# Products with v and scores of two pairs of heads in one run on TensorE, from the third tile on

## What was changed

The scores and v products of pairs 2i and 2i+1 get the same place from pair 8 on for v products, and from pair 10 on for scores. The transpositions get four lags ahead of that place (`LAGS`), the work on scores four distances of 0.6 group behind theirs (`APART`). The odd pair's products with v go to `p_in`, the transpositions' bank, and `probs` waits until that bank has been read. Some places of ScalarE's and VectorE's work for the next stage move too.

```diff
--- before.py
+++ after.py
@@ -160,7 +160,7 @@
 AROUND = {
     "SP": {"k": ("score", -5.0), "q": ("score", -5.05), "v": ("values", -5.0)},
     "PE": {"score": ("score", 0.01), "probs": ("probs", 0.0), "values": ("values", 0.0)},
-    "ACT": {"exp": ("score", 0.4), "safe": ("score", 1.0), "p": ("probs", 0.2), "x_hi": ("values", 0.3)},
+    "ACT": {"exp": ("score", 0.4), "safe": ("score", 0.45), "p": ("probs", 0.2), "x_hi": ("values", 0.3)},
     "DVE": {"max": ("score", -0.2), "invert": ("score", 0.9), "x_lo": ("values", 0.5)},
     "POOL": {"norm": ("score", 1.0)},
 }
@@ -168,15 +168,18 @@
 END = LAYER1_AT[PLAIN]
 AHEAD = {
     "SP": {"s_in0": END - 11.9, "s_in1": END - 5.9},
-    "ACT": {"xs_hi0": END - 8.75, "xs_hi1": END - 8.7, "xs_hi4": END - 8.3, "s_hi0": END - 7.8, "xs_hi2": END - 4.6,
+    "ACT": {"xs_hi0": END - 8.3, "xs_hi1": END - 8.25, "xs_hi4": END - 8.2, "s_hi0": END - 7.8, "xs_hi2": END - 4.6,
             "xs_hi3": END - 4.5, "xs_hi5": END - 3.8, "xs_hi6": END - 3.6},
-    "DVE": {"t_of0": END - 8.8, "xs_lo0": END - 8.4, "xs_lo1": END - 8.0, "xs_lo4": END - 7.7, "s_loa0": END - 6.8,
+    "DVE": {"t_of0": END - 8.8, "xs_lo0": END - 7.85, "xs_lo1": END - 7.3, "xs_lo4": END - 6.8, "s_loa0": END - 6.5,
             "t_of1": END - 5.1, "t_of2": END - 4.8, "t_of3": END - 4.7, "xs_lo2": END - 3.8, "xs_lo3": END - 3.7,
             "xs_lo5": END - 2.8, "xs_lo6": END - 1.8},
     "POOL": {"s_sum0": END - 9.7, "s_los0": END - 7.5, "s_sum1": END - 0.9},
 }
 
 STEP_APART = 0.8
+TWICE = 2 * PAIRS
+APART = 0.6
+LAGS = (3.5, 2.8, 2.1, 1.3)
 OF_PAIRS = ("k", "q", "score", "values", "x_hi", "x_lo")
 GROUP_AT = {"PE": 0.5, "ACT": 1.05, "DVE": 1.05}
 
@@ -190,15 +193,17 @@
         first, last = SPREAD
         return first + (GROUPS * GROUP[0] - last - first) * u / (PAIRS - 1)
     first, last = LAYER1_AT[1] + REST[0], LAYER1_AT[PLAIN] - REST[1]
-    return first + (last - first) * (n - 2 * PAIRS) / (ALL_PAIRS - 2 * PAIRS - 1)
+    return first + (last - first) * (n - n % 2 + 1 - TWICE) / (ALL_PAIRS - TWICE - 1)
 
 
 def place(kind, i, near):
 
     n, part = (i, 0) if kind in OF_PAIRS else (PAIR_OF[i], STEP[i][2])
     if near == "score":
-        return spot(n - LEAD[n // PAIRS]) + STEP_APART * part
-    return spot(n) - (LAG[n // PAIRS][part] if near == "probs" else 0)
+        return spot(n - LEAD[n // PAIRS]) + (0 if kind in OF_PAIRS else APART * (2 * (n % 2) + part) if n >= TWICE + 2 else STEP_APART * part)
+    if near == "probs":
+        return spot(n) - (LAGS[2 * (n % 2) + part] if n >= TWICE else LAG[n // PAIRS][part])
+    return spot(n)
 
 
 def words_of(text):
@@ -418,6 +423,10 @@
 
         return slice(i * D, (i + 1) * D)
 
+    def o_of(n):
+
+        return p_in if n >= TWICE and n % 2 else o_ps
+
     def x_block(k, tile):
         return x_raw[:, tile, 2 * k:2 * k + 2, :]
 
@@ -618,9 +627,18 @@
                                    start=True, stop=True, skip_group_check=True)
             mm.then_inc(scored, 1)
 
+        def values_free(before):
+
+            if before < PAIRS * PLAIN:
+                after(pe, x_lo, before + 1)
+            else:
+                pe.wait_ge(x_hi, before + 1)
+
         def probs(s):
             pe.wait_ge(normed, s + 1)
             after(pe, p_copied, s)
+            if PAIR_OF[s] >= TWICE + 2:
+                values_free(PAIR_OF[s] // 2 * 2 - 1)
             for i in range(NB):
                 mm = pe.transpose(p_in[:, i * P:(i + 1) * P], prob[:, s % PROBS, i, :], ident[:, :])
             mm.then_inc(p_turned, 1)
@@ -630,17 +648,17 @@
             for s in range(first, end):
                 pe.wait_ge(v_in[s % V_BUFS], 16 * (s // V_BUFS + 1))
             pe.wait_ge(p_copied, end)
-            if n <= PAIRS * PLAIN:
-                after(pe, x_lo, n)
+            if n < TWICE + 2:
+                after(pe, x_lo, min(n, TWICE))
             else:
-                pe.wait_ge(x_hi, n)
+                values_free(n - 2)
             for s in range(first, end):
                 for b in range(NB):
 
                     for h in range(2):
                         to = ((s - first) * NB + b) * BLK
                         at = (b // 2 * 2 + h) * P + b % 2 * BLK
-                        mm = pe.matmul(o_ps[half_of(h), to:to + BLK], v2[:, s % V_BUFS, b, half_of(h)],
+                        mm = pe.matmul(o_of(n)[half_of(h), to:to + BLK], v2[:, s % V_BUFS, b, half_of(h)],
                                        pT[:, s % PROBS, at:at + BLK], start=True, stop=True, skip_group_check=True)
             mm.then_inc(valued, 1)
 
@@ -830,7 +848,7 @@
             act.wait_ge(valued, n + 1)
             a, u = divmod(n, PAIRS)
             to = x_of(n, 0) if a < PLAIN else x_raw[:, a - PLAIN, u, :]
-            act.activation(to, o_ps[:, 0:TOKENS[a]], ACT.Copy).then_inc(x_hi, 1)
+            act.activation(to, o_of(n)[:, 0:TOKENS[a]], ACT.Copy).then_inc(x_hi, 1)
 
         def layer1(t, gr):
             bank, cols, done = acc_of(t, gr)
@@ -1098,7 +1116,7 @@
 
         def x_lo_of(n):
             dve.wait_ge(x_hi, n + 1)
-            lo(x_of(n, 1), o_ps[:, 0:TOKENS[n // PAIRS]], x_of(n, 0)).then_inc(x_lo, 1)
+            lo(x_of(n, 1), o_of(n)[:, 0:TOKENS[n // PAIRS]], x_of(n, 0)).then_inc(x_lo, 1)
 
         def weights_lo(n, kc):
             dve.wait_ge(w_hi[KC * n + kc], 1)
```

## The program it belongs to

```python
scores = scale * np.matmul(q, k.transpose(0, 1, 3, 2))   # q, k, v: (4, 8, 576, 64)
scores = np.where((rel >= 0) & (rel < 64), scores, -1e9)
attn = softmax(scores)                                     # max taken off, sum + 1e-9
x = np.matmul(attn, v)            # as (2304, 512)
h = np.maximum(np.maximum(x @ w1, x @ w2), x @ w3)         # 512 -> 768
y = h @ w_out                                              # 768 -> 512
z = y @ moe2_w_in                                          # 512 -> 2048
z = np.where(z >= 1, z, np.where(z <= -1, 0, (z + 1) ** 2 / 4))
out = z @ moe2_w_out                                       # 2048 -> 512
```

## Baseline

| | |
|---|---|
| time, median of 3 (lowest to highest) | 735.06 us (734.7 to 735.08) |
| profiled execution, its own time | 734.79 us |
| span of its trace | 733.0 us |
| TensorE busy | 724.9 us, 99% |
| TensorE weight loads busy | 642.7 us |
| ScalarE, VectorE, GpSimd busy | 364.5, 344.7, 359.8 us |
| chain that ended last, TensorE's share | 96% |
| granted TensorE clock | 1.00 of full speed |

### One profiled run, no edit

How to read it: one execution, slowest core, us unless ns; L and a number is a source line. 1 busy time by engine, 2 the same in 40 slices (tenths; PEclk the granted TensorE clock), 3 DMA queues, 4 the chain that set the end, 5 groups by cost and what they waited for, 6 DMA issues and landing times.

```text
span 733.0 us, 12837 instructions
## 1 busy us (share of the span) xinstructions
PE 724.9 (99%) x4652; PEld 642.7 (88%) x4652; DVE 344.7 (47%) x799; ACT 364.5 (50%) x849; POOL 359.8 (49%) x294
## 2 busy tenths in 40 slices
PE   8999999999999999999999999999999999999998
PEld 6898888888788889999998899988999988998986
DVE  5643234227654545623256334645454452366324
ACT  6875545654344443643445634564554364355332
POOL 4641222135566631763187832767774375268221
PEclk9999999999999999999999999999999999999999
DMA  9853323111221210110011110021110004001302
GB/s 339 303 201 112 96 91 119 58 59 59 87 57 58 58 58 1 58 57 0 1 58 57 45 44 1 1 86 54 62 58 0 2 1 172 2 0 59 115 1 87
DMA packets 28793, 50.91 MB, mean 69 GB/s; under 512 B 2368, under 2 KB 8384, under 8 KB 28736
## 3 DMA queue, kind: packets, MB, share of 16 engines
q1 hardware_dynamic: 28304, 49.69, 20.2%
q10 hardware_dynamic: 432, 0.46, 0.2%
HBM read 42.27 MB, written 7.86 MB: 68 GB/s over the span
## 4 chain that ended last, share of the span: by engine, by line
PE 96%; DVE 2%; DMA 1%; POOL 1%; issue 0%; ACTq 0%; ACT 0%; DVEq 0%
PE wide L790 27%; PE bank L770 24%; PE wide L671 15%; PE wide L743 10%; PE wide L720 8%; PE bank L720 3%; PE bank L643 3%; PE wide L616 2%; PE bank L625 2%; PE wide L656 1%; DMA q<-q_dram 1%; POOL prob L1349 1%; DVE part_in L1290 0%; DVE xs L1074 0%; DVE h L1111 0%; DVE prob L1087 0%
## 5 line engine op out<-in xcount | busy, mean ns | idle before, releaser
L790 PE MATMUL wide<-w4s,gT 128*128 128x512 f32 x864 | 205.6, 392 | 0.0
L1341 POOL TENSOR_TENSOR gT<-g,gT 128x384 fp32r<-128x384 f32 x96 | 111.4, 1170 | 175.0 <-ACT gT L807 175.0
L790 PEld LDWEIGHTS wide<-w4s,gT 128*128 128x128 f32 x864 | 161.4, 188 | 32.0 <-POOL gT L1341 0.5
L770 PE MATMUL bank<-yT,w3s 128*128 128x384 f32 x1008 | 183.6, 336 | 0.0
L770 PEld LDWEIGHTS bank<-yT,w3s 128*128 128x128 f32 x1008 | 177.1, 188 | 4.1 <-DVE g L1282 0.3
L671 PE MATMUL wide<-xT,w 128*128 128x512 f32 (+1 forms) x600 | 131.0, 369 | 0.8 <-DVE h L1111 0.8
L1264 DVE TENSOR_TENSOR pu<-bank,pu 128x384 f32<-128x384 f32 x72 | 40.1, 557 | 174.7 <-PE bank L770 172.8
L671 PEld LDWEIGHTS wide<-xT,w 128*128 128x128 f32 x600 | 99.3, 189 | 19.1 <-DVE h L1111 1.9
L1000 ACT ACTIVATE g_sq<-g_sq,half 128x384 f32<-128x384 f32 x96 | 59.0, 616 | 85.5 <-DVE g_sq L1276 83.5
L1349 POOL TENSOR_TENSOR prob<-prob,row_inv 128x512 f32<-128x512 f32 x36 | 39.1, 1087 | 108.0 <-DVE row_inv L1093 107.8
L743 PE MATMUL wide<-h1s,wo 128*128 x432 | 75.1, 334 | 0.0
(11 more groups left out here) (87 smaller groups left out, 766.1 us busy)
## 6 DMA issues: line engine op xcount, KB each, us to landing
v<-v_dram SPq DMA_DIRECT2D x36, 256.0 KB, 4.1
raw<-w_dram SPq DMA_DIRECT2D x16, 512.0 KB, 3.6
h<-moe_w_dram SPq DMA_DIRECT2D x12, 384.0 KB, 6.3
k<-k_dram SPq DMA_DIRECT2D x16, 288.0 KB, 4.9
s_raw<-moe_w_dram SPq DMA_DIRECT2D x9, 512.0 KB, 3.9
q<-q_dram SPq DMA_DIRECT2D x16, 256.0 KB, 5.0
part_dram<-o_sb SPq DMA_DIRECT2D x12, 256.0 KB, 2.0
part_in<-part_dram SPq DMA_DIRECT2D x2, 1536.0 KB, 7.3
```

The lines of the kernel that those rows point to most:

```text
L770: mm = pe.matmul(bank[:, 0:MTOK], w3s[j % HALF_F][:, wp, W_OF[m], kc * P:(kc + 1) * P], yT[:, m, yp, kc, :], start=(m in (0, 1, 3) and kc ...
L790: mm = pe.matmul(acc4[b], gT[:, k, gp, tb * P:(tb + 1) * P], w4s[pair_f(g) % HALF_F][:, wp, f, :], start=(first and x == 0), stop=(last an ...
L1341: return pool.tensor_tensor(dst, src, high.bitcast(F32), ALU.subtract)
```

## A guess before measuring

The prediction took TensorE to bound the stage and summed 735.1 - 2.7 (merging) + 6 (waits) + 1 (conversions) = 739.4 us. It settled on 738.8 us, range 734.0 to 742.5, with chance 0.73 for slower.

## Timing with the edit

The kernel now needs 0.75% more time.

The changed kernel takes 740.69 us (median of 6, 740.35 to 742.72) where the kernel before takes 735.11 us: a ratio of 1.0075, 95% interval 1.0063 to 1.0086. It is slower by 5.6 us.

A forecast was written before the change was run, and what follows sets the result against it.

The forecast's parts named there:

- Where the transpositions would stand: On TensorE, four transposition runs fall into three gaps between groups, so two stand back to back in each double run.
- The size of one wait: The second adjacent transposition run waits for ScalarE's copy of the shared bank: 1.0 us idle, six times, 6 us.
- The conversions of xs: At the stage's end, three conversions of 1.05 us each stand ahead of a copy in ScalarE's order: 1 us added.
- What merging saves: On TensorE, merged v products and scores save about 0.45 us for each of six double runs, 2.7 us in all.
- The unrounded sum of the forecast: Whole kernel: 739.4 us, before settling on 738.8 us because some of the wait may be smaller.
- The strongest way to the other side: Merged runs save 1 us or more each, copies cost only 0.7 us: about 733.2 us; chance of faster 0.15.

## Afterwards

### Why the forecast held: the direction was right, one term of the sum was half its size

The main cause of the 5.6 us is one wait. From the third tile on the attention of two pairs of heads forms a double run, six in all. In each of them the change puts two transposition runs back to back. Both write the same PSUM bank, and the second has to wait until ScalarE has copied the first. With every other run sent to a second bank, and the order of all engines unchanged, the kernel took 732.59 us against 740.69 us. The waits cost 8.1 us; what is left of the change gains 2.5 us against the kernel before.

**Where the transpositions would stand.** The forecast worked out from the new places, in groups of layer 1 ahead of the products with v, that four transposition runs fall into three gaps, so that two are adjacent in each double run. The trace has exactly that: in the third double run 105.30 and 106.63 us; in the fourth 125.84 is alone and 129.03 and 130.36 are adjacent, and so on.

**The size of one wait.** The forecast put 1.35 us between the two starts, from a copy that begins 0.64 us after the transpositions and takes 0.60 us, and 1.0 us lost, six times. In four double runs the distance is 1.33 to 1.37 us, and the loss against two banks is 0.92 us (20.54 against 19.62 us per double run). In the fifth the distance is 2.04 us, since four exponentials and a sum stand ahead of the copy in ScalarE's order. The forecast had let that copy start at once. All six together, without the conversions, are 6.3 us by the traces against 6 us foreseen. That the total came so close is partly luck: five waits were a little shorter than 1.0 us, and the fifth, not foreseen, was 1.6 us.

**The conversions of xs.** The forecast named three conversions of 1.05 us ahead of one of the copies and gave them 1 us, without a working. They cost 2.0 us: the copy could have started 0.64 us after 170.84, at 171.48 us, and started at 173.50. The distance is 3.33 us there, 1.33 us when they are placed behind the copy, and the kernel then took 738.64 us, 2.05 us less. This term was half its size. (The row that it read shows only conversions from `x_raw`; ahead of the copy stand two of these and one from `h`, 1.04 us long.)

**What merging saves.** The forecast gave 0.45 us for each double run, 2.7 us in all, of which its rows show only 0.08 us (a group before v products lasts 2.93 us, one before a transposition 2.85 us). It is 0.53 us (20.15 to 19.62 us), 3.2 us in all. The v products of a second pair add 0.93 us (2.01 less 1.08) and its scores 0.87 us (1.91 less 1.04), where a run of its own takes 1.08 and 1.04 us: 0.15 and 0.17 us of fixed cost. With only the v products merged 0.16 us came back. Of the rest, 0.12 us is the gap that no longer stands between two groups of layer 1: 24 matmuls in a row take 5.58 us (99.72 to 105.30) where two groups of 2.85 us took 5.70. The last 0.09 us is about what the forecast had read off, one group less that is followed by v products.

**What was left out.** The moved places were taken to cost only through the conversions. Alone, in the kernel before, they cost 0.1 to 1.4 us by the interval. In the changed kernel's own trace TensorE waits 0.7 us for ScalarE's copies in the first 62 us, against 0.2 us before: 0.5 us. And the clock: in the profiled run of the changed kernel TensorE sat idle for 2.73 us up to 174.17 us, and from within the microsecond at 175 us to 179 us its granted clock was 0.50 of full speed, 1.2 GHz instead of 2.4. The twelve matmuls of that stretch took 1.5 us more. Of the six runs this one and one of 741.67 us have a mean clock of 0.998; the other four have 1.000 and took 740.35 to 740.77 us, although the kernel with its wait is the same. So the median has little of it, but the profile has: the two profiled spans are 7.9 us apart and the medians 5.6 us. The Trainium skill, "TensorE: Matmul & The Clock Gate", section "What's actually happening", says that the chip gates TensorE's clock between two rates by how busy the engine has recently been; the trace agrees, with 0.50 behind this idle stretch and 1.00 in the rest of the trace. Which idle stretch was needed isn't shown: after the wait of 0.73 us at 106.63 it stayed at 1.00.

With these sizes the sum is 735.1 - 3.2 + 6.3 + 2.0 + 0.5 = 740.7 us, and 740.69 us was measured. That the two meet so closely is chance: the first 62 us differ between the profiles (TensorE waited 2.2 us for loads of q after and 0.6 us before, but 1.2 us for GpSimd's normalisation only before), and no term stands for that. The unrounded sum of the forecast, 739.4 us, was closer than the 738.8 us that it settled on: it took off 0.6 us because a wait might be smaller, and what it had left out lay on the other side.

**The strongest way to the other side**, by the forecast, was that merging saves 1 us or more per double run and a copy costs only 0.7 us. Neither held: 0.53 us and 0.92 us.

That the second run has to wait at all is the kernel's own wait. The Trainium skill, "PSUM — Partial Sum Buffer", section "PSUM bank collisions raise a hardware error", says that TensorE must not write a bank while ScalarE reads it in the same 32 partitions, even in other columns. No run here tests it. By it, giving the two runs the two halves of the columns of one bank would not have helped, where a second bank did.

### What to carry to other kernels

When runs of small matmuls are merged or moved, look at what ends up side by side: two adjacent users of one PSUM bank pay the whole round trip through the engine that empties it, here 1.33 us from start to start, while a change between kinds of matmul costs only 0.1 to 0.2 us. Give neighbours different banks before making the order denser: the densest order tried, with two such neighbours twice per double run, took 731.98 us with two banks and 747.03 us with one. And read the order of the emptying engine too, since every instruction ahead of the copy (0.4 us per exponential, 0.95 us per conversion from start to start) can be added to the wait.

### What the runs showed of the hardware

- One stretch of 2.73 us without work on TensorE was followed, about 1.5 us after work began again, by 3 to 4 us at half clock in one profile; the matmuls in it took 1.5 us more than elsewhere. It doesn't follow each time: four of the six runs of that kernel had a mean clock of 1.000. In the profiled run of the kernel with two neighbours twice per double run the clock stayed at 1.00 behind an idle stretch of 1.92 us.
- The mean clock of a run alone doesn't show where such a fall came, or that a wait like this one caused it: runs of the kernel before, which has none in its attention stretch, have means of 0.998 to 1.000 as well, with 736.33 us in one of 0.998.
- A run of 32 small matmuls of one kind has a fixed cost of 0.15 to 0.17 us on TensorE beside the 0.9 us that its matmuls add, although the engine shows no idle time at the transition.
- GpSimd's normalisation took 1.96 us where it ran beside VectorE's work on xs, and 1.04 us elsewhere, also at the same place once the conversions had been moved behind the copy.
